# Attention and two MLPs: V weighed in two bursts of five key blocks for each pair of heads, in place of four pieces

**Profile.** The page is one execution under the profiler, slowest core; times in us unless marked ns, Lnnn a source line. Parts: engine busy times, 40 slices in busy tenths (PEclk is TensorE's granted clock), DMA queues, the critical chain, the costliest instruction groups (busy, mean ns, idle before and its releaser), DMA issues.

```text
span 956.7 us, 19985 instructions
## 1 busy us (share of the span) xinstructions
PE 930.1 (97%) x6400; PEld 828.1 (87%) x6400; DVE 522.2 (55%) x1177; ACT 430.8 (45%) x826; POOL 495.3 (52%) x777
## 2 busy tenths in 40 slices
PE   5999999999999999999999999999999999999998
PEld 5777777777777699999999999999999888888886
DVE  5999999998998555333332323232344644444443
ACT  4777777777777544323232323232334423222221
POOL 7888887878875477333333333333383333333330
PEclk9999999999999999999999999999999999999999
DMA  5434434444333100000000001010033111111101
GB/s 145 118 97 136 133 107 122 119 128 135 100 116 100 43 8 26 26 26 25 27 25 26 25 0 49 0 47 24 1 112 110 55 47 46 44 44 44 44 23 34
DMA packets 62646, 60.67 MB, mean 63 GB/s; under 512 B 13328, under 2 KB 54288, under 8 KB 62608
## 3 DMA queue, kind: packets, MB, share of 16 engines
q1 hardware_dynamic: 51152, 46.02, 17.5%
q10 hardware_dynamic: 11456, 14.16, 4.4%
HBM read 36.18 MB, written 14.16 MB: 53 GB/s over the span
## 4 chain that ended last, share of the span: by engine, by line
PE 88%; issue 4%; DVE 4%; ACT 3%; ACTq 1%; DMA 0%; POOL 0%; SPq 0%; POOLq 0%; DVEq 0%
PE rows_ps L1177 21%; PE rows_ps L1233 10%; PE rows_ps L1129 7%; PE bank_d L1112 7%; PE turn_a L1092 6%; PE turn_a L1197 5%; PE turn_b L1197 5%; PE bank_d L1197 5%; PE bank_c L1197 5%; PE bank_d L1255 5%; PE bank_c L1255 5%; PE bank_c L1080 2%; DVE row_max L668 2%; ACT probs L864 2%; PE turn_b L1097 1%
## 5 line engine op out<-in xcount | busy, mean ns | idle before, releaser
L430 POOL TENSOR_TENSOR act_l<-gate,act_h 128x288 fp32r<-128x288 f32 x128 | 103.2, 806 | 224.1 <-ACT act_h L955 224.1
L735 DVE TENSOR_TENSOR gate<-rows_ps,half_relu 128x288 f32<-128x288 f32 x128 | 58.6, 458 | 264.2 <-ACT half_relu L951 262.3
L1177 PE MATMUL rows_ps<-x_h,wi_h 128*128 128x288 f32 x512 | 151.7, 296 | 0.0
L1177 PE MATMUL rows_ps<-x_h,wi_l 128*128 128x288 f32 x512 | 151.2, 295 | 0.0
L1177 PE MATMUL rows_ps<-x_l,wi_h 128*128 128x288 f32 x512 | 150.5, 294 | 0.0
L864 ACT ACTIVATE probs<-rows_ps,row_max 128x576 f32<-128x576 f32 x144 | 107.0, 743 | 49.3 <-DVE row_max L668 41.5
L674 DVE SCALAR_TENSOR_TENSOR probs<-rows_ps,thresh,probs 128x576 f32<-128x576 f32 x144 | 117.6, 817 | 21.0 <-ACT probs L864 20.6
L955 ACT ACTIVATE act_h<-gate 128x288 fp32r<-128x288 f32 x128 | 56.9, 445 | 154.0 <-PE bank_d L1197 89.8
L1129 PE MATMUL rows_ps<-k_t,q_t 128*128 128x288 f32 x640 | 117.6, 317 | 3.3 <-DVE q_t L656 1.8
L951 ACT ACTIVATE half_relu<-rows_ps,halves 128x288 f32<-128x288 f32 x128 | 64.0, 500 | 119.0 <-PE rows_ps L1177 118.8
L668 DVE TENSOR_REDUCE row_max<-rows_ps 128x1 f32<-128x576 f32 x144 | 106.2, 740 | 6.7 <-PE rows_ps L1129 6.4
(11 more groups left out here) (137 smaller groups left out, 2102.4 us busy)
## 6 DMA issues: line engine op xcount, KB each, us to landing
q_t<-q_t SPq DMA_DIRECT2D x30, 320.0 KB, 4.4
stage<-in_moe_w_in SPq DMA_DIRECT2D x24, 256.0 KB, 3.0
x_raw<-x_scratch SPq DMA_DIRECT2D x8, 576.0 KB, 4.0
x_scratch<-x_sb ACTq DMA_DIRECT2D x8, 576.0 KB, 3.4
q_raw<-in_q SPq DMA_DIRECT2D x16, 256.0 KB, 2.7
k_raw<-in_k SPq DMA_DIRECT2D x16, 256.0 KB, 2.6
v_raw<-in_v SPq DMA_DIRECT2D x16, 256.0 KB, 2.7
wo_raw<-in_moe_w_out SPq DMA_DIRECT2D x8, 512.0 KB, 4.1
```

The costliest lines, as they stand in the source:

```text
L430: pool.tensor_tensor(dst, src, rounded.bitcast(F32), ALU.subtract).then_inc(done, 1)
L1177: ins = pe.matmul(rows_ps[:, 0, m % 2, 0:CH], w[:, t, P * f:P * f + P], x[:, e, t, :], start=(i == 0), stop=(i == len(jobs) - 1))
```

**Timings so far.**

| what | value |
|---|---|
| median of 3 runs | 957.68 us (957.15 to 959.07) |
| profiled execution, its own time | 958.46 us |
| span of its profile | 956.7 us |
| TensorE (PE) busy | 930.1 us, 97% of the span |
| VectorE (DVE) busy | 522.2 us, 55% |
| ScalarE (ACT) busy | 430.8 us, 45% |
| GpSimd (POOL) busy | 495.3 us, 52% |
| granted TensorE clock (1 is full) | 1.0 |

**Computes.**

```python
def _attn_ref(q, k, v, tau):                 # q, k, v: (4, 8, 576, 64) float32
    scale = 1.0 / np.sqrt(q.shape[-1])
    scores = scale * np.matmul(q, k.transpose(0, 1, 3, 2))
    thresh = np.max(scores, axis=-1, keepdims=True) - tau
    scores = np.where(scores >= thresh, scores, -1000000000.0)
    scores = scores - np.max(scores, axis=-1, keepdims=True)
    attn = np.exp(scores)
    attn = attn / (np.sum(attn, axis=-1, keepdims=True) + 1e-09)
    return np.matmul(attn, v).astype(np.float32)
...
    x = np.ascontiguousarray(attn_out.transpose(0, 2, 1, 3)).reshape(B * S, H * D)
    x = _moe_ref(x=x, **moe_kwargs)          # x @ w_in, a gate, @ w_out: 512 -> 2048 -> 512
    return _moe2_ref(x=x, **moe2_kwargs)     # h * softmax(h), layer norm, @ w_out: 512 -> 1024 -> 512
```

**Patch.** The weighing of the two groups of a pair is done in slots 2 and 6 of the nine (counted from 0), all five key blocks at once, in place of pieces of two and three blocks in slots 1 and 3 and of three and two blocks in slots 5 and 7.

```diff
-    WEIGH_AT = {1: (0, 0, 2), 3: (0, 2, 5), 5: (1, 0, 3), 7: (1, 3, 5)}
+    WEIGH_AT = {2: (0, 0, 5), 6: (1, 0, 5)}
```

**Predicted.** TensorE and VectorE, tied by two score tiles, bound attention. Four rounds at 4.95 and five at 4.15 make 40.6 us against 38.75: 1.85 us, about 7.5 bodies, 14 us; 971 us, range 960 to 984.

**Outcome.** Run time went up by 2.6%.

The changed kernel takes 982.89 us (982.65 to 983.05) against 957.77 us: a ratio of 1.0257, 95% interval 1.0243 to 1.027, 25.1 us slower. Nearly all of it comes in attention: in the two traces the last row maximum starts at 320.6 us before and at 344.5 us after, 23.9 us later, and the span grows from 956.7 to 980.8 us, 24.1 us.

A forecast was written before the change was run, and what follows sets the result against it.

The forecast's parts named there:

- tied through the two score places: Attention: only two tiles of scores fit, so TensorE may score the next two only as VectorE's masks end.
- a round cannot be shorter than VectorE's work: Attention rounds of two tiles: VectorE's work sets the floor, about 4.15 us a round as an estimate.
- weighing taken out of light rounds: Five of nine rounds stay without weighing; what leaves them returns only as idle TensorE time, as in a 1.21 us wait.
- wait for buffers: Buffers were to come free no later than before, so the prediction added no new wait there.
- that of the light rounds: Five rounds without weighing in two pairs of heads, each put at VectorE's floor of 4.15 us.
- One round of 4.23 us: Attention before: first maximum at 204.61 to the next at 208.84 us, read as a round without weighing, TensorE waiting 1.21 us.
- The rounds with bursts: Four of nine rounds, summed at 4.95 us each; the next maximum was put at about 4.75 to 5.25 us.
- The bursts had been reckoned at 2.45 and 3.0 us: Weighing pieces of 1.45 and about 1.0 us, and of 1.77 and 1.23 us, joined into bursts of those lengths.
- a lead of 0.7 to 1 us: In a heavy round TensorE starts perhaps that far ahead of VectorE, since scores end before the maximum can begin.
- a rival theory: Number of pieces or late slot costs; both kernels with four pieces would take the same time. No chance given.

**Why the kernel became slower, and where the forecast stood.**

**The main cause.** Attention goes in rounds of two tiles, nine rounds to a body of two pairs of heads; a round is timed from its first row maximum to that of the next. Five key blocks weighed in one go, a burst, keep TensorE for 2.3 or 2.8 us between the scores of one round and the scores of the next. The kernel has only two PSUM places for scores, so VectorE meanwhile has just the maxima and masks of two tiles and one copy, runs out, and waits 0.5 to 1.5 us for the turned tile behind the burst, and in places for the scores too. The four bursts of a body cost 0.69, 1.12, 0.75 and 0.65 us, 3.2 of the 41.97 us that a body now takes (38.76 before); the measured 25.1 us are 7.8 bodies of that. With bursts only in the second pair of a body the kernel took 969.7 us, with bursts only in the first 970.2 us (the kernel before took 958.4 us beside them), and in each the delay sat in the rounds where two pieces followed each other with no scores between and, with bursts in the second pair, in the round behind the last one. With bursts cut to three of the five blocks, in the same two slots, it took 956.7 us, as fast as the kernel before, and VectorE's wait for turned tiles fell from 26.2 to 8.7 us; it had been 8.2.

**What the forecast had right.** It said that VectorE and TensorE are tied through the two score places, that a round cannot be shorter than VectorE's work, and that weighing taken out of light rounds, those without a burst, is lost as waiting of TensorE. The trace after shows just that: four of the five rounds without weighing kept their time to 0.01 us, while TensorE's waits there for ScalarE's copies rose from 9.9 to 27.4 us in the stretch from 40 to 330 us. Those waits are not the cause: with bursts of three blocks they were 32.8 us and the kernel was fast. The forecast added no wait for buffers, and hardly one came: ahead of its weighing TensorE was idle for 1.0 us in all, against 0.6 us before.

**What it had too small.** It forecast 1.85 us a body and 14 us in all, 971 us with a range of 960 to 984; 3.21 and 25.1 us came. The measured 982.9 us lie one microsecond inside the range, which is owed to the range's width and not to the sum. The main mis-sized term was that of the light rounds, put at 4.15 us each, 20.75 for five; they take 21.84.

- About half of that, 0.5 us, was in the kernel before as well: its five rounds without a burst after the change took 21.3 us then (3.95, 4.51, 4.08, 4.51 and 4.22). One round of 4.23 us had been read, its floor put at 4.15 and its neighbours taken to be like it, and the sum so made was set against a measured body of 38.75 us. An estimate of the absolute level, made a little low, was subtracted from a measurement, and its error went into the difference whole. Taking each round's measured time and adding only what the burst adds to it would have avoided that.
- The other half, 0.55 us, is a delay that the forecast did not have: a burst at the end of the body passes it on to the next round, which has no weighing. There the second maximum waited 0.67 us for scores.
- The rounds with bursts, put at 4.95 us each, average 5.03, 0.3 us a body more. Two terms in them were off in opposite directions. The bursts had been reckoned at 2.45 and 3.0 us and took 2.31 and 2.84. TensorE had been given a lead of 0.7 to 1 us ahead of VectorE, and at the end of the second tile's scores it hardly has one: in the costliest round the turn behind them began at 232.22 us, 0.39 us after the first maximum, since these scores had had to wait for the second mask of the round before, and in the other three of that body between 0.20 us ahead of it and 0.30 us after. The kernel before showed as much in the round that the forecast read, whose first maximum starts at 204.61 us and the turn behind the second scores 0.31 us later:

```profile
204.92 0.60 PE L1092 MATMUL turn_a<-ident,probs 128*128 128x128 f32 x4
```

**Why the rounds without bursts are not alike.** In part this is an addition of VectorE on two numbers a row, the 1e-9 put on the row sums, which lasts between 0.16 and 0.9 us. The timeline of the kernel after shows it at the end of the round with the costliest burst, where GpSimd is idle, and at the end of the long light round that follows, with GpSimd's operation beside it:

```profile
237.15 0.16 DVE L682 TENSOR_SCALAR row_sum_eps<-row_sum 128x2 f32<-128x2 f32 x1
...
241.18 0.87 POOL L430 TENSOR_TENSOR k_s<-k_raw,k_s 128x320 fp32r<-128x320 f32 x1
241.18 0.89 DVE L682 TENSOR_SCALAR row_sum_eps<-row_sum 128x2 f32<-128x2 f32 x1
...
241.99 0.74 DVE L668 TENSOR_REDUCE row_max<-rows_ps 128x1 f32<-128x576 f32 x1
```

Where it runs alone it takes 0.16 us; where it starts together with a GpSimd operation that splits k it ends with it, 0.89 us later, and the maximum follows. The Trainium skill, page "SBUF — State Buffer", section "Who interferes with whom", says that a VectorE operation in a mode that uses both of its port pairs, which a `tensor_scalar` like this addition can enter if its operands allow it, and a GpSimd operation shut each other out for a whole instruction. By that rule the addition would wait for the split, and the trace agrees, 0.89 against 0.16 us. No run took GpSimd's operation away, so the rule itself is not tested here.

**What that taught about the cause.** With this addition left out of the changed kernel, the light rounds lost 2.26 us a body and the rounds with bursts took 1.81 us of it back; the kernel came to 979.2 us, 3.7 us faster only. Each light round with a burst round behind it kept, together with that one, its time to 0.02 us; all of the gain was in the one light round that another light round follows. So VectorE's work does set the length of a light round, as the forecast had it, but ahead of a burst its time is slack. By the timeline, what bounds the pair of rounds is TensorE's chain from the masks through two scores, a turn and the burst to the next turn.

**What to carry to other kernels.**

When two engines pass work through a place that holds only two tiles, the in-order engine's side work is best spread evenly over the rounds. In this kernel pieces of up to 1.8 us cost nothing, bursts of 2.3 and 2.8 us cost 0.65 to 1.12 us each, and rounds without it gave nothing back. Forecast such a move round by round from each round's measured time, adding the overrun alone, follow the in-order engine's chain through a light round and the burst behind it together, and look whether the round after that is delayed too. A long wait of an engine in the light rounds is no proof that it costs anything; ask what the engine at the bottleneck was doing then.

**What the runs showed that was not expected.**

A VectorE addition on two numbers a row took 38.5 us in 72 calls in the kernel before, 0.53 us on average, against 0.16 us where GpSimd was idle. Whether the kernel before would be faster without it, no run shows; the changed kernel gained 3.7 us. And the total times of the two kernels with bursts in one pair of a body alone, 969.7 and 970.2 us, are so near each other that they would by themselves have fitted a rival theory, that the slot or the number of pieces counts and both pairs gain alike from a return to four pieces; the times of the rounds told the two apart.
